# Linear attention inside a three-stage kernel: the state product moves from the head of a unit to right behind the scores, ahead of the next transposes

**Profiler page.** The page is one execution under the profiler, slowest core; times in us unless marked ns, Lnnn a source line. Parts: engine busy times, 40 slices in busy tenths (PEclk is TensorE's granted clock), DMA queues, the critical chain, the costliest instruction groups (busy, mean ns, idle before and its releaser), DMA issues.

```text
span 583.0 us, 9300 instructions
## 1 busy us (share of the span) xinstructions
PE 572.9 (98%) x3415; PEld 487.8 (84%) x3415; DVE 359.6 (62%) x561; ACT 362.5 (62%) x645; POOL 261.5 (45%) x219
## 2 busy tenths in 40 slices
PE   8998989999999999999999999999999999999997
PEld 7887768888898999889999788888888888888886
DVE  4877576554747557877576867655555445555544
ACT  3545332433545455555455888887787877787874
POOL 0044786674000000000001678787677776676773
PEclk9999999999999999999999999999999999999999
DMA  9998396655888997567572920000100000100001
GB/s 188 223 234 174 96 349 251 261 218 221 318 326 303 349 314 292 205 212 261 195 245 82 362 107 1 1 1 0 73 0 0 1 0 0 73 1 2 0 1 72
DMA packets 70696, 87.59 MB, mean 150 GB/s; under 512 B 42112, under 2 KB 58752, under 8 KB 67584
## 3 DMA queue, kind: packets, MB, share of 16 engines
q1 hardware_dynamic: 58032, 83.92, 43.2%
q10 hardware_dynamic: 12624, 3.15, 3.0%
HBM read 62.42 MB, written 24.64 MB: 149 GB/s over the span
## 4 chain that ended last, share of the span: by engine, by line
PE 89%; POOL 4%; DMA 3%; SPq 2%; DVE 1%; ACT 1%; issue 0%; POOLq 0%; DVEq 0%
PE bank L1233 22%; PE bank L1120 14%; PE bank L1121 14%; PE bank L1122 14%; PE bank L1166 14%; PE bank L1143 6%; DMA staged<-in_moe_w_in 2%; PE bank L1056 1%; POOL w_in L985 1%; PE bank L1067 1%; DMA raw_k<-in_k 1%; PE bank L1107 1%; PE bank L1174 1%; POOL wc_odd L997 1%; POOL wc_even L997 1%; PE bank L1252 1%
## 5 line engine op out<-in xcount | busy, mean ns | idle before, releaser
L1018 POOL TENSOR_TENSOR upper<-upper,hsq 128x512 f32<-128x512 f32 x48 | 62.2, 1296 | 217.1 <-ACT upper L605 217.1
L1120 PE MATMUL bank<-x_hi,w_in 128*128 128x512 f32 (+1 forms) x384 | 150.5, 392 | 2.5 <-DVE bank L828 1.8
L1121 PE MATMUL bank<-x_lo,w_in 128*128 128x512 f32 (+1 forms) x384 | 149.8, 390 | 0.0
L1122 PE MATMUL bank<-x_hi,w_in 128*128 128x512 f32 (+1 forms) x384 | 149.5, 389 | 0.0
L1233 PE MATMUL bank<-w_out,g_hi 128*128 128x512 f32 x376 | 115.8, 389 | 0.0
L882 DVE SCALAR_TENSOR_TENSOR bank<-bank,guess 128x512 f32<-128x512 f32 (+1 forms) x48 | 33.0, 688 | 97.1 <-ACT guess L622 97.1
L1120 PEld LDWEIGHTS bank<-x_hi,w_in 128*128 128x128 f32 x384 | 72.2, 188 | 18.5 <-DVE bank L828 2.7
L1122 PEld LDWEIGHTS bank<-x_hi,w_in 128*128 128x128 f32 x384 | 72.1, 188 | 15.3
L1121 PEld LDWEIGHTS bank<-x_lo,w_in 128*128 128x128 f32 x384 | 72.3, 188 | 13.6
L1233 PEld LDWEIGHTS bank<-w_out,g_hi 128*128 128x128 f32 x376 | 70.6, 188 | 14.6
L1030 POOL TENSOR_TENSOR g_lo<-g,g_hi 128x512 fp32r<-128x512 f32 x47 | 63.4, 1348 | 28.1 <-ACT g_hi L568 28.1
(11 more groups left out here) (114 smaller groups left out, 910.3 us busy)
## 6 DMA issues: line engine op xcount, KB each, us to landing
wc_even<-kept_combinations SPq DMA_DIRECT2D x8, 1792.0 KB, 7.9
wc_odd<-kept_combinations SPq DMA_DIRECT2D x8, 1792.0 KB, 7.3
staged<-in_moe_w_in SPq DMA_DIRECT2D x32, 256.0 KB, 3.7
staged<-in_moe_w_out SPq DMA_DIRECT2D x32, 256.0 KB, 4.2
kept_combinations<-wc_even SPq DMA_DIRECT2D x4, 1792.0 KB, 6.3
kept_combinations<-wc_odd SPq DMA_DIRECT2D x4, 1792.0 KB, 5.8
kept_w<-w_out SPq DMA_DIRECT2D x13, 512.0 KB, 4.3
w_out<-kept_w SPq DMA_DIRECT2D x13, 512.0 KB, 5.6
```

Source lines behind the costliest of these rows:

```text
L1018: pool.tensor_tensor(upper[:, f % 2, :], upper[:, f % 2, :], hsq[:, :], ALU.mult).then_inc(p_half, 1)
L1120: nc.tensor.matmul(ps, hi, xh, start=kc == 0, stop=False)
L1121: nc.tensor.matmul(ps, hi, xl, start=False, stop=False)
L1122: last = nc.tensor.matmul(ps, lo, xh, start=False, stop=kc == KC - 1)
```

**Old kernel.**

- median of 3 runs: 584.05 us (583.86 to 584.06)
- profiled execution: 584.74 us, span 583.0 us
- TensorE busy: 572.9 us (98%)
- VectorE, ScalarE, GpSimd busy: 359.6, 362.5, 261.5 us
- mean DMA rate: 150 GB/s
- attention on TensorE: about 7 to 62 us of the span
- granted TensorE clock: 1.00 throughout

**Task.**

```python
batch, n_heads, seq, head_dim = (2, 8, 768, 64)
gamma = 1.0 - 2.0 ** (-5.0 - np.arange(H))
for t in range(S):
    state = gamma[None, :, None, None] * state + np.einsum('bhd,bhe->bhde', k[:, :, t], v[:, :, t])
    y[:, :, t] = scale * np.einsum('bhd,bhde->bhe', q[:, :, t], state)
x = y.transpose(0, 2, 1, 3).reshape(1536, 512)
# layer 1: w_in 512x2048, w_out 2048x512
h = x @ w_in;  x = (np.maximum(h, 0.0) + alpha * np.minimum(h, 0.0)) @ w_out
# layer 2: the same sizes, a rational function between the products
h = x @ w_in;  P = a[0] + a[1] * h + a[2] * h**2 + a[3] * h**3
Q = 1.0 + np.abs(b[0]) * np.abs(h) + np.abs(b[1]) * h**2
out = (P / (Q + 1e-06)) @ w_out
```

**Modification.** The eight matmuls of state times q of unit u+1 become a function of their own. It is called in the loop's turn u, behind the scores of unit u+1 and behind the wait for the low output of unit u, and ahead of the transposes of unit u+2. Before, it was called at the head of turn u+1, behind those transposes and that wait. For the last unit it also moves ahead of `l1_first(0)`, a first-layer product, and the separate wait for the copied state that stood there goes.

```diff
@@ -1088,18 +1088,20 @@
             def y_tile(p, j):
                 return y_ps[j][p % 2 * D:(p % 2 + 1) * D, p // 2 * P:(p // 2 + 1) * P]
 
+            def between_chunks(u, r):
+
+                pe.wait_ge(state_copied, u - 1)
+                for p in range(PAIRS):
+                    for j in range(2):
+                        rows = slice(j * D, (j + 1) * D)
+                        last = nc.tensor.matmul(y_tile(p, j), state[rows, r, p * D:(p + 1) * D],
+                                                qT[rows, r, p * P:(p + 1) * P],
+                                                start=p < 2, stop=False, skip_group_check=True)
+                last.then_inc(inter_done, 1)
+
             def outputs(u, r):
 
                 first = u < 2
-                if not first:
-                    pe.wait_ge(state_copied, u - 1)
-                    for p in range(PAIRS):
-                        for j in range(2):
-                            rows = slice(j * D, (j + 1) * D)
-                            last = nc.tensor.matmul(y_tile(p, j), state[rows, r, p * D:(p + 1) * D],
-                                                    qT[rows, r, p * P:(p + 1) * P],
-                                                    start=p < 2, stop=False, skip_group_check=True)
-                    last.then_inc(inter_done, 1)
                 pe.wait_ge(probs_ready, 2 * u + 2)
                 pe.wait_ge(v_loaded[u % 3], 16 * (u // 3) + 16)
                 for j in range(2):
@@ -1179,8 +1181,6 @@
 
             for u in range(UNITS):
                 if u == UNITS - 1:
-
-                    pe.wait_ge(state_copied, UNITS - 2)
                     l1_first(0)
                 outputs(u, u % 2)
                 if u == 0:
@@ -1189,12 +1189,14 @@
                     key_values(u + 1, (u + 1) % 2)
                 if 0 < u < UNITS - 1:
                     scores(u + 1, (u + 1) % 2)
+                if u < UNITS - 1:
+                    pe.wait_ge(x_lo_ready, u + 1)
+                if 0 < u < UNITS - 1:
+                    between_chunks(u + 1, (u + 1) % 2)
                 if u + 2 < UNITS:
                     transposes(u + 2, u % 2)
                 if u == UNITS - 1:
                     l1_first(1)
-                else:
-                    pe.wait_ge(x_lo_ready, u + 1)
 
             l1_first(2)
             for f in range(NF - 1):
```

**After the run.** New time over old: 1.0014, so close to no change.

| | before | after |
|---|---|---|
| median, 19 runs each | 584.08 us | 584.92 us |
| lowest, highest | 583.62, 585.21 us | 584.34, 585.56 us |
| profiled execution, its span | 584.74, 583.0 us | 585.27, 583.5 us |
| TensorE idle in 70 to 75 and 85 to 90 us of the span | 1.83 us | 1.10 us |

The ratio is 1.0014 (95% interval 1.0008 to 1.002): 0.84 us, or 0.14%, slower.

The account below looks back on a forecast made before the run. The prediction took TensorE, without idle time between attention units, as the bound: 2.6 us of stalls, less 1.8 absorbed in later idle time, plus 0.2 for later loads, about 1.0 us, gave 585.0 us, range 583.6 to 586.8 us.

Parts of the forecast that it names:

- The main cause: Attention turns: transposes and ScalarE's copies move behind the state product, so keys times values waits; some 2.6 us in seven turns.
- the chain from the start of the transposes to the end of the state copy: Attention turn: q and k copies, then state copy, take 2.20 us, against 1.84 us of TensorE work left.
- a stall of 0.35 to 0.4 us and turns of 4.6 us: Ahead of keys times values, in each of the seven turns with both steps; turns were 4.20 us before.
- 2.6 us of lateness: TensorE in the attention: the stalls of seven turns, about 0.35 to 0.4 us each, taken together.
- 1.8 us of it vanish in TensorE's idle time behind the attention: After the attention: TensorE's idle times of 1.02 and 0.81 us, waiting for first-layer weights, absorb up to 1.8 us.
- 0.2 us for later loads: End of attention: some weight loads start later as the issue queue follows the turns; adds 0.2 us, DMA backlog hiding part.
- the strongest counter-argument: First-layer weight loads: DMA bandwidth alone fixes arrival, slower turns drain the backlog, idle times swallow the delay; 584.1 us.
- The rival: Last attention turns: low-output wait ahead of state product and transposes costs, holding TensorE 0.73 and 0.72 us; no chance given.

**Why the prediction was right, and which of its terms were not.**

**The main cause, as predicted.** The change took no work off TensorE, which was full in the steady turns, and it moved the transposes behind the state product. ScalarE's queue holds the copies of q and k and behind them the copy of the state, so all three moved too, and the product of keys and values, which needs that copy, now waits: 0.23 to 0.26 us in each of seven turns, 4.41 us a turn instead of 4.20. This stall is the main cause of the 0.84 us. With the state copied ahead of q and k, TensorE's order as changed, the stall went, turns were 4.20 us again, and the time was that of the kernel before (584.25 against 584.28 us, ratio 0.9998, 0.9988 to 1.0008); the change as it stands is at 1.0014 (1.0008 to 1.002). With the move in the steady units alone it was 1.0011 (1.0002 to 1.002), with the move in the last two units alone 0.9994 (0.9985 to 1.0003). The losses are small enough that these intervals touch or overlap at their ends, but both ways of taking the stalls out brought the old time back, and both kernels that have them are slower. The queue's order is what does it: in the changed trace the state product had ended at 28.09, the copies of q and k ran from 28.71, and the state's copy only from 29.68. The Trainium skill, Perfetto Trace Analysis, section Tensor Engine Instruction (MATMUL, LD_WEIGHTS), says that ScalarE and VectorE take their instructions strictly first in, first out. The trace agrees: the state's copy, free to run from 28.09, ran 1.59 us later, behind the two copies ahead of it.

**A term that was too large.** The prediction took the chain from the start of the transposes to the end of the state copy, 2.20 us, as ScalarE's own, and set a stall of 0.35 to 0.4 us and turns of 4.6 us. The rows of the kernel before, the two copies on ScalarE, show why it was not:

```profile
31.77 0.60 ACT L424 ACTIVATE qT<-bank 128x512 f32<-128x512 f32 x1 [1.47 <-PE bank L1056]
...
32.26 0.59 ACT L424 ACTIVATE kT<-bank 128x512 f32<-128x512 f32 x1
```

The copy of the state came at 32.90, that is 0.64 us behind the copy of k at 32.26; in the changed kernel it came 0.48 us behind it (29.20, 29.68). Before, it did not wait for ScalarE's queue alone but for the end of the state product at 32.77, which still read the old state (the kernel's `copy_state` waits for it); it ran 0.13 us behind that end, as it did in the kernel that copies the state first (27.95 and 28.08). The change moved that product away from it, so the chain became 2.05 us (28.02 to 29.68 and 0.39 more), and the lost time 0.21 us a turn, 1.5 us in seven, not 2.6.

**Two ways to the end were added up, and the sum was near by luck.** The prediction took 2.6 us of lateness, let 1.8 us of it vanish in TensorE's idle time behind the attention, and added 0.2 us for later loads: 1.0 us. But these are two ways to one end: either TensorE is so late that its idle time is used up, or the chain of a weight load and GpSimd's splits that it waits for is itself later, and the later of the two sets the time. The first, 0.8 us of the predicted sum, did not come about. In the trace TensorE was 1.31 us late at the second first-layer product, its idle time behind it shrank by only 0.73 us, and 1.10 of 1.83 us were left. The second was put too low: the chain was 0.54 us later and not 0.2, and it carries all of the difference in span (0.5 us). So the cause and the direction were right, and the nearness of 1.0 to the measured 0.84 us was luck.

That TensorE's lateness is hidden behind that chain was tested by taking the chain away: with the eighth block of first-layer weights loaded ahead of three small loads of constants, at 54.02 and 54.99 us in the two orders instead of 57.14 and 57.47, the old order fell to 581.71 us and the new one only to 583.66 us. The distance became 1.95 us instead of 0.84, and the span then followed TensorE. In that pair of traces TensorE was 2.24 us late, of which 0.96 us is that the old order ran earlier than in its first trace: its last k was scaled 0.96 us earlier, which is not explained.

**A place that absorbs and was overlooked.** The prediction carried all stalls to the end of the attention. Before, TensorE had waits of 0.74 us (for the scaled k) and 0.53 us (for the masked scores) in its last turns, and stalls ahead of them are swallowed there. With the move in units 2 to 9 alone, and so with all seven stalls, the last turn from scores to scores took 3.90 us instead of 5.37, and the second first-layer product started at

```profile
61.71 0.50 PE L1122 MATMUL bank<-x_hi,w_in 128*128 128x512 f32 x1
```

against 61.80 us in the kernel before. That kernel took 584.77 us all the same. The kernels whose last two units were moved have the product at 62.38 us (those units alone), 62.63 us (the state copied first) and 63.11 us (the whole change), and the first two of them lost nothing. So how late TensorE was there does not tell which kernel was slower. In all these traces the span follows the start of GpSimd's splits to 0.2 us, so what the stalls cost reached the end by the chain of loads and GpSimd.

**What the strongest counter-argument said.** It said that the bandwidth of the DMAs alone fixes when weights arrive. For one load of first-layer weights, which lands 7.38 us after its issue (43.52) in the kernel before, one pair of traces fits it: GpSimd's split behind it started at 50.98 us in both orders, although TensorE's outputs of the unit before had slipped by 1.39 us (45.30 to 46.69). But that start lies between 50.07 and 51.81 us in the traces of the other kernels, and it differs by 0.98 us between the two orders with the early load (50.07 and 51.05 us), so the equality may be chance. For the next load of the chain it did not hold.

**What stays open.** How the stalls made the next load late is not shown. From GpSimd's split behind the load of 7.38 us to its first split for the product that follows, the two kernels with the stall took 12.83 us (whole change) and 13.01 us (units 2 to 9 alone), and the four without it, with their loads in the old order, 12.24 to 12.45 us; the difference of 0.4 to 0.8 us is about the size of the loss. Two traces with the stall, the whole change and units 2 to 9 alone, have a long issue of the small load of constants ahead of it (2.38 and 2.44 us); the kernel before, the one with the state copied first and the one with repeated transposes but no stall have 2.06, 2.08 and 2.18 us; the kernel whose last units alone were moved has 2.29 us. Single executions of one kernel differ by more than 1 us, so one trace each is a hint at most. The kernel before with its turns slowed by repeated transposes, 0.22 us each, gave 1.0006 (0.9995 to 1.0016), which does not decide whether lateness of any origin would do it.

**The rival.** TensorE's wait for the low output, now ahead of the transposes, was the other candidate: 1.7 us in three waits in the changed kernel. The prediction said that it costs nothing in most turns. It cost nothing in the time measured either: 2.3 us of it in the kernel with only the last two units moved, and 2.4 us in the one with the state copied first, came without a loss. This holds as long as GpSimd's chain sets the end. With that chain taken away, TensorE waited 0.72 us ahead of the last state product in the new order and 0.18 us ahead of the first-layer product in the old one, so a part of the 1.95 us may be this wait; how much of it the stalls cost there was not measured.

**What to carry to other kernels.**

Moving work within a full engine gains nothing by itself; look at what now comes later on the other engines' queues, and which wait it was that set the start of the next step before. An instruction that stands behind others in a queue and also waits for another engine shows at most the later of the two, so ask what it waits for in the code before its chain is summed for a new order. Two delays that meet at one wait are not added: the later one counts. And a lateness may be hidden behind an unrelated chain: a change measured at 0.84 us here cost 1.95 us once one load of weights had been issued earlier, so a small loss or gain is worth measuring again after such a chain is gone.

**What was not expected of the hardware.**

The issue of one load of constants (`a_sb`, four numbers to all 128 partitions, 2 KB in all) held the queue of issues for 1.90 to 2.44 us in the eight traces. The size of a load does not tell this: the 256 KB loads of weights took 0.37 us (52.98 in the kernel before, and the one put right ahead of the constants) but also 2.13 to 2.80 us (four of them from 22 to 38 us of the span). What makes the difference is not shown. Loading the next weights ahead of the three loads of constants brought GpSimd's next splits forward by 3.96 us in the old order (63.28 to 59.32), of which 0.91 us was there ahead of that load already, and the time down by 2.25 us (583.96 to 581.71 us).
